# Interleaving a down product with the up products of the unit two ahead, in a float32 gated MLP behind a dynamic convolution

## The chip, the cores and the metric

The kernel runs on one core of a Trainium2 chip. The metric is the device time of one execution in microseconds (us). A core has TensorE (PE in the profile, with its weight loads listed as PEld), VectorE (DVE), ScalarE (ACT), GpSimd (POOL) and SyncE (SP, which here only issues DMAs). Each engine works through its own instructions in order; semaphores tie the engines together.

## The reference

Two steps on 4 x 4096 tokens of width 192, all in float32. First a convolution whose weights are computed for each token: 8 heads, 7 taps, weights by a softmax over the taps. Then a gated MLP with 1536 hidden columns.

```python
w = softmax(weight_gen, axis=-1)              # [4, 4096, 8, 7]
attn[b, s, head] = sum_k w[b, s, head, k] * x[b, s - 6 + k, head]     # 24 columns a head
x = attn.reshape(16384, 192)
gate = 1.0 / (1.0 + np.exp(-(x @ w_gate)))    # [16384, 1536]
val = x @ w_val
out = gate * val @ w_out                      # [16384, 192]
```

## The kernel before

Products are made to float32 accuracy from operands split into a high and a low part (float32r): `a_hi`, `a_lo`, `w1_hi`, `w1_lo` and so on. The 16384 tokens are 32 **tiles** of 512 tokens; two tiles make a **pair** (16 pairs). For each tile the 1536 hidden columns are 12 **units** of 128 (`FC = 12`). So the program has 384 units. The first two pairs and the last are written out; the pairs between are a hardware loop.

For a unit, PE makes a **gate** product and a **val** product (`up_half`, L761), each five matmuls of 512 columns (three over the first 128 rows of x, two over the packed last 64), into one of three PSUM banks `up_ps`, used in turn. ACT takes the sigmoid of the gate product (`sig`, L386). DVE multiplies it with val (`hid`, L553). ACT rounds that to `h_hi` (L391); DVE subtracts for `h_lo` (L557). Then PE makes the unit's **down** product (`down`): for each of four blocks of 128 tokens one matmul of 384 columns with `h_hi` as weights (L791; w_out's high and low part side by side) and one of 192 columns with `h_lo` (L794). It accumulates in `y_ps` over the 12 units of a tile. After the last one ACT copies `y_ps` in halves (`copy_y`, L401) and DVE adds the high and low columns.

PE runs two units ahead: iteration `k` issues gate and val of unit `k + 2`, then down of unit `k`. Four waits tie this together. Gate of unit `k + 2` waits for `hid` of unit `k`; val of unit `k + 2` for the sigmoid of unit `k + 1`, since it takes over that gate's bank; down of `k` waits for `h_lo` of `k`; and the first gate of a tile waits for that tile's `a_hi`, `a_lo` and `a_rem`. The last come from the convolution (DVE, 14 steps a tile): the result is transposed, by PE for the first five tiles (`turn`, L739 and L742, through the bank `turn_ps`, which is free for the second part when DVE has made `a_lo` of the first), by DVE and 24 DMAs from SP for the other 27 (`flip`, `shuffle`).

ACT's order for a unit is the sigmoid, then `h_hi` when `hid` is there. Once for each pair but the last it also takes an exponential for the softmax of the pair ahead (`exp`, L360): at unit 3 of a pair in the loop, unit 7 of the second pair, unit 12 of the first. Exponential and sigmoid need different function tables, so the built program has an `ACT_TABLE_LOAD` ahead of the exponential and another ahead of the next sigmoid; casts need none.

Of the kernel before, what the change touches and what calls it, by code (L numbers as in the profile page):

```python
# [12 lines left out]
P = 128  # L13


def dynamic_conv_glu_kernel(nc, x, weight_gen, w_gate, w_val, w_out, out):
# [49 lines left out]
    with ExitStack() as ctx:  # L66
        def sb(name, shape, dt):
            return ctx.enter_context(nc.sbuf_tensor(name, shape, dt))
# [13 lines left out]
        w2_raw = sb("w2_raw", [P, FC, D], F32)  # L82
        w2_parts = sb("w2_parts", [P, FC, 2, D], F32R)

        spark = sb("spark", [P, 1], F32)
        top = sb("top", [P, 2 * TI, H], F32)
        total = sb("total", [P, 2 * TI, H], F32)
        share = sb("share", [P, 2 * TI, H], F32)
# [19 lines left out]
        h_lo = [sb(f"h_lo{i}", [P, N], F32R) for i in range(HB)]  # L108
        y_parts = sb("y_parts", [P, TI, 2, D], F32)
        y = [sb(f"y{i}", [P, TI, D], F32) for i in range(2)]  # L110

        def bank(name):
            return ctx.enter_context(nc.psum_tensor(name, [P, 512], F32))
# [41 lines left out]
        y_half_done = sem("y_half_done")  # L155
        y_copied = sem("y_copied")
        y_done = sem("y_done")
        y_tail_done = sem("y_tail_done")
        stored = [sem(f"stored{i}") for i in range(2)]

# [83 lines left out]
        def _(sp):  # L244
# [94 lines left out]
            for pair in range(PAIRS - 3, PAIRS):  # L339
                pair_steps(pair)  # L340
            for half in range(2):
                sp.wait_ge(y_tail_done, half + 1)
# [13 lines left out]
        def _(act):  # L356
# [36 lines left out]
            def copy_y(pair, i, half):  # L393
# [5 lines left out]
                else:  # L399
                    act.wait_ge(y_part_done, FC * (t + 1))  # L400
                act.copy(y_parts[:, 2 * half:2 * half + 2].rearrange("p i a d -> p i (a d)"),  # L401
                         y_ps[:, 2 * half:2 * half + 2, 0:2 * D]).then_inc(y_copied, 1)

            def w1_parts_hi(q):
                cols = slice(2 * q * P, (2 * q + 2) * P)
                act.wait_ge(w1_loaded[[low <= 2 * q < past for low, past in GROUPS].index(True)], 96)
                act.copy(w1_hi[:, :, :, cols], w1_raw[:, :, :, cols]).then_inc(w1_hi_done, 1)
# [19 lines left out]
            def tiles(pair, last):  # L427


                first = isinstance(pair, int) and pair == 0  # L430
                for k in range(2, 2 * FC + 2):
                    s = 2 * FC * pair + k
                    there = k < 2 * FC or not last
                    if there:
                        sigmoid(s, k)
                    if first and k % FC == FC - 1:
                        a_parts_hi((k + 1) // (2 * FC), (k + 1) // FC % 2, 1)
                    exp_at = {0: EXP_AT_FIRST, 1: EXP_AT_SECOND}[pair] if static(pair) and pair < 2 else EXP_AT
                    if k == exp_at and not last:
                        exp(pair + 1)  # L440
                    if k % FC == 1:
                        copy_y(pair, k // FC - 1, 0)
                    if there:
                        hidden_hi(s, k)
                    if k % FC == 1:
                        copy_y(pair, k // FC - 1, 1)
                    if first and k in (3, 5):
                        w1_parts_hi(4 + (k - 3) // 2)
                    for half in range(1 if first else 2):
                        if k == turn_at(pair, half):  # L450
# [6 lines left out]
            with nc.Fori(2, PAIRS - 1, engines=[act.engine], hint_back_edge=True) as pair:  # L457
                tiles(pair, False)
            tiles(PAIRS - 1, True)

        @block.vector
        def _(dve):
# [255 lines left out]
            tiles(PAIRS - 2, False)  # L718
            tiles(PAIRS - 1, True)
            dve.wait_ge(stored[1], 16 * (PAIRS - 1))  # L720
            for half in range(2):
                blocks = slice(2 * half, 2 * half + 2)
                dve.wait_ge(y_copied, 2 * (TILES - 1) + half + 1)
                dve.tensor_tensor(y[1][:, blocks], y_parts[:, blocks, 0], y_parts[:, blocks, 1], ALU.add)\
                    .then_inc(y_tail_done, 1)

        @block.tensor
        def _(pe):
            def turn(pair, i, half):


                t = 2 * pair + i
                pe.wait_ge(conv_step, CONV * (t + 1))
                bank = turn_bank(pair, i, half)
                if bank is turn_ps:
                    wait(pe, a_lo_done, APARTS * t + half)
# [42 lines left out]
                for g in range(2):  # L779
                    up_half(0, 0, 0, g, range(3, 5))  # L780

            def down(pair, k):

                j = k % FC
                t = 2 * pair + k // FC
                pe.wait_ge(h_lo_done, 2 * FC * pair + k + 1)
                for b in range(TI):
                    if j == 0 and b % 2 == 0:
                        wait(pe, y_copied, 2 * (t - 1) + b // 2 + 1)
                    cols = slice(b * P, (b + 1) * P)  # L790
                    pe.matmul(y_ps[:, b, 0:2 * D], h_hi[k % HB][:, cols],  # L791
                              w2_parts[:, j].rearrange("p a d -> p (a d)"),
                              start=(j == 0), stop=False, skip_group_check=True)
                    mm = pe.matmul(y_ps[:, b, 0:D], h_lo[k % HB][:, cols], w2_parts[:, j, 0],  # L794
                                   start=False, stop=(j == FC - 1), skip_group_check=True)
                    if j == FC - 1 and b == 1:
                        mm.then_inc(y_half_done, 1)
                mm.then_inc(y_part_done, 1)

            def warm():  # L800

# [1 line left out]
                          start=True, stop=True, skip_group_check=True)  # L803

            pe.wait_ge(w1_hi_done, 1)
            for n in range(CONV - 8, CONV):
                pe.wait_ge(conv_step, n)
                for _ in range(2):
                    warm()
# [7 lines left out]
            def tiles(pair, last):  # L817

                first = isinstance(pair, int) and pair == 0
                for k in range(2 * FC):  # L820
                    ahead = k + 2
                    if not (last and ahead >= 2 * FC):
# [46 lines left out]
```

## Time and profile before

| | us |
|---|---|
| Median of 3 runs | 1363.15 (1363.05 to 1363.18) |
| The profiled execution, its own time | 1362.98 |
| Its span in the trace | 1361.2 |
| PE busy | 1342.8 (99% of the span) |
| DVE busy | 1025.1 (75%) |
| ACT busy | 600.3 (44%) |

The span runs from the first to the last recorded instruction; 1.8 us of the execution's time lie outside it. Matmuls overlap in the records, so the time that one costs is read from start to start, not from its duration.

### The profile page before, as it was taken

To read this page: it belongs to the slowest core of one execution; us is meant where nothing else is said; L and a number is where in the kernel's file an instruction comes from. 1 tells how busy PE (TensorE), PEld (TensorE's weight loads), DVE (VectorE), ACT (ScalarE), POOL (GpSimd) and SP (SyncE) were. 2 spreads that over 40 slices of the span, in tenths; PEclk is the share of its full clock that TensorE was granted. 3 is DMA by queue.
4 is the path that set the end of the run, shared out by engine and by line. 5 is a ranking of instruction groups with operands and counts; after the bars stand their busy time and mean duration, and the time that the engine had idled before them with its cause. 6 is when DMAs were issued, how large, how long until landed. Compare 5 with 4: busy or idle time off the path is not lost.

```text
span 1361.2 us, 20097 instructions
## 1 busy us (share of the span) xinstructions
PE 1342.8 (99%) x6958; PEld 1167.2 (86%) x6958; DVE 1025.1 (75%) x1479; ACT 600.3 (44%) x957; POOL 0.7 (0%) x6
## 2 busy tenths in 40 slices
PE   6999999999999999999999999999999999999998
PEld 4888888888888888888888888888888888888887
DVE  8887877777777778777787777787777777777743
ACT  4544444444543445444354443544444454344443
POOL 0000000000000000000000000000000000000000
PEclk9999999999999999999999999999999999999999
DMA  7110111201112111121011111111120111101000
GB/s 227 37 41 20 41 37 53 59 20 47 55 40 59 23 46 53 40 59 52 20 53 49 47 52 23 53 47 47 52 58 21 46 56 40 52 22 46 20 13 24
DMA packets 109361, 63.00 MB, mean 46 GB/s; under 512 B 95136, under 2 KB 100124, under 8 KB 109336
## 3 DMA queue, kind: packets, MB, share of 16 engines
q1 hardware_dynamic: 109238, 62.38, 16.1%
q10 hardware_dynamic: 98, 0.30, 0.1%
q8 instruction: 14, 0.23, 0.1%
q14 instruction: 11, 0.09, 0.0%
HBM read 39.43 MB, written 12.58 MB: 38 GB/s over the span
## 4 chain that ended last, share of the span: by engine, by line
PE 96%; SPq 1%; DVE 1%; issue 1%; DMA 0%; ACT 0%; ACTq 0%; DVEq 0%
PE up_ps L761 65%; PE y_ps L791 21%; PE y_ps L794 10%; SPq L298 1%; PE y_ps L802 0%; DMA x_in<-in_x_dram 0%; SPq L304 0%; DVE tap_x L218 0%; ACT sig L386 0%; DMA turned_rem<-flip_rem 0%; DVE acc L223 0%; DVE hid L553 0%; DVE x_in L563 0%; DVE h_lo L557 0%; PE turn_ps L739 0%
## 5 line engine op out<-in xcount | busy, mean ns | idle before, releaser
L553 DVE TENSOR_TENSOR hid<-up_ps,sig 128x512 f32<-128x512 f32 x384 | 265.6, 692 | 269.0 <-PE up_ps L761 114.8
L791 PE MATMUL y_ps<-w_parts,h_hi 128*128 128x384 f32 x1536 | 460.0, 354 | 0.0
L391 ACT CAST h_hi<-hid 128x512 fp32r<-128x512 f32 x384 | 237.9, 620 | 444.3 <-DVE hid L553 430.1
L794 PE MATMUL y_ps<-w_parts,h_lo 128*128 128x192 f32 x1536 | 384.8, 251 | 0.0
L386 ACT ACTIVATE sig<-up_ps 128x512 f32<-128x512 f32 x384 | 230.4, 600 | 258.5 <-PE up_ps L761 258.1
L761 PE MATMUL up_ps<-a_hi,w_hi 128*128 128x512 f32 x768 | 310.8, 405 | 0.9 <-ACT a_hi L376 0.5
L794 PEld LDWEIGHTS y_ps<-w_parts,h_lo 128*128 128x128 f32 x1536 | 292.5, 190 | 14.7
L761 PE MATMUL up_ps<-a_lo,w_hi 128*128 128x512 f32 x768 | 303.5, 395 | 0.0
L761 PE MATMUL up_ps<-a_rem,w_hi 128*128 128x512 f32 x768 | 303.5, 395 | 0.0
L761 PE MATMUL up_ps<-a_hi,w_lo 128*128 128x512 f32 x768 | 303.4, 395 | 0.0
L791 PEld LDWEIGHTS y_ps<-w_parts,h_hi 128*128 128x128 f32 x1536 | 288.4, 188 | 16.6 <-DVE h_lo L557 0.2
L557 DVE TENSOR_TENSOR h_lo<-hid,h_hi 128x512 fp32r<-128x512 f32 x384 | 264.2, 688 | 48.8 <-ACT h_hi L391 45.5
L761 PE MATMUL up_ps<-a_rem,w_lo 128*128 128x512 f32 x768 | 300.5, 391 | 0.0
L218 DVE TENSOR_TENSOR tap_x<-x_in,taps 128x768 f32<-128x768 f32 x192 | 182.3, 950 | 0.0
L761 PEld LDWEIGHTS up_ps<-a_rem,w_lo 128*128 128x128 f32 x768 | 144.0, 188 | 35.8
L761 PEld LDWEIGHTS up_ps<-a_rem,w_hi 128*128 128x128 f32 x768 | 143.6, 187 | 35.9 <-DVE a_rem L544 0.3
L761 PEld LDWEIGHTS up_ps<-a_lo,w_hi 128*128 128x128 f32 x768 | 143.9, 187 | 32.8
L761 PEld LDWEIGHTS up_ps<-a_hi,w_hi 128*128 128x128 f32 x768 | 144.2, 188 | 19.5 <-DVE w_lo L568 0.8
L761 PEld LDWEIGHTS up_ps<-a_hi,w_lo 128*128 128x128 f32 x768 | 145.4, 189 | 16.8
L223 DVE TENSOR_TENSOR acc<-acc,tap_x 128x768 f32<-128x768 f32 x160 | 151.8, 949 | 0.0
L401 ACT COPY y_parts<-y_ps 128x768 f32<-128x768 f32 x64 | 51.2, 802 | 35.2 <-PE y_ps L794 35.2
L218 DVE TENSOR_TENSOR acc<-x_in,taps 128x768 f32<-128x768 f32 x32 | 30.4, 949 | 0.2 <-DMA x_in<-in_x_dram 0.2
(47 smaller groups left out, 322.5 us busy)
## 6 DMA issues: line engine op xcount, KB each, us to landing
x_in<-in_x_dram SPq DMA_DIRECT2D x30, 960.0 KB
out_dram<-y SPq DMA_DIRECT2D x31, 384.0 KB, 2.3
turned_main<-flip_main SPq DMA_DIRECT2D x432, 16.0 KB, 1.8
gen<-in_weight_gen_dram SPq DMA_DIRECT2D x16, 224.0 KB, 4.6
turned_rem<-flip_rem SPq DMA_DIRECT2D x216, 16.0 KB, 1.8
w_raw<-in_moe_w_out_dram SPq DMA_DIRECT2D x1, 1152.0 KB, 6.4
w_raw<-in_moe_w_gate_dram SPq DMA_DIRECT2D x6, 128.0 KB, 6.5
w_raw<-in_moe_w_val_dram SPq DMA_DIRECT2D x6, 128.0 KB, 6.6
```

Source lines behind the costliest of these rows:

```text
L218: return eng.tensor_tensor(dst[:, rows].rearrange("p i (h g) -> p i h g", h=H), heads[:, rows], weights[:, rows].unsqueeze(3).to_broadcast ...
L223: return eng.tensor_tensor(dst[:, rows], acc[:, rows, cols], tap[:, rows, cols], ALU.add)
L298: sp.dma_start(turned_main[c * BLK:(c + 1) * BLK].rearrange("p (b q j) -> p b q j", b=TI, j=BLK)[:, :, q], flip_main[q * BLK:(q + 1) * BLK ...
L386: act.activation(sig[k % 2][:], gate_ps(k)[:], ACT.Sigmoid).then_inc(sig_done, 1)
L391: act.copy(h_hi[k % HB][:], hid[k % 2][:]).then_inc(h_hi_done, 1)
L401: act.copy(y_parts[:, 2 * half:2 * half + 2].rearrange("p i a d -> p i (a d)"), y_ps[:, 2 * half:2 * half + 2, 0:2 * D]).then_inc(y_copied, 1)
L553: dve.tensor_tensor(hid[k % 2][:], val_ps(k)[:], sig[k % 2][:], ALU.mult).then_inc(hid_done, 1)
L557: dve.tensor_tensor(h_lo[k % HB][:], hid[k % 2][:], h_hi[k % HB][:].bitcast(F32), ALU.subtract).then_inc(h_lo_done, 1)
L761: mm = pe.matmul(ps[:], w, a[:], start=(n == 0), stop=(n == 4))
L791: pe.matmul(y_ps[:, b, 0:2 * D], h_hi[k % HB][:, cols], w2_parts[:, j].rearrange("p a d -> p (a d)"), start=(j == 0), stop=False, skip_gro ...
L794: mm = pe.matmul(y_ps[:, b, 0:D], h_lo[k % HB][:, cols], w2_parts[:, j, 0], start=False, stop=(j == FC - 1), skip_group_check=True)
```

## The change

PE no longer makes a whole val product and then a whole down product. It takes them in turns: one matmul of val, a down block (384 and 192 columns), the next of val, the next block, and so on; val's fifth matmul comes last. Counts and sizes of matmuls stay. On ACT the `h_hi` of a unit goes ahead of the exponential, and both halves of `y_ps` are copied ahead of `h_hi`. In the first pair the transposes of the next tile's first part move from behind val to between gate and val. The transpose of a tile's first part waits for 13 of its 14 convolution steps, and two of the 16 filler matmuls at the start go. In the last unit ACT copies only the low columns of each block and DVE adds block by block out of PSUM. `spark`, a buffer of 4 bytes a partition, is declared last, which moves all buffers that were declared behind it.

```diff
-        spark = sb("spark", [P, 1], F32)
         top = sb("top", [P, 2 * TI, H], F32)
...
         y = [sb(f"y{i}", [P, TI, D], F32) for i in range(2)]
+
+        spark = sb("spark", [P, 1], F32)
...
+            def copy_last_y(b):
+
+                act.wait_ge(y_block_done, b + 1)
+                wait(act, y_done, TILES - 1)
+                act.copy(y_parts[:, b, 1], y_ps[:, b, D:2 * D]).then_inc(y_block_copied, 1)
+
...
                     exp_at = {0: EXP_AT_FIRST, 1: EXP_AT_SECOND}[pair] if static(pair) and pair < 2 else EXP_AT
+                    if k % FC == 1 and there:
+                        for half in range(2):
+                            copy_y(pair, k // FC - 1, half)
+                    if there:
+                        hidden_hi(s, k)
                     if k == exp_at and not last:
                         exp(pair + 1)
-                    if k % FC == 1:
-                        copy_y(pair, k // FC - 1, 0)
-                    if there:
-                        hidden_hi(s, k)
-                    if k % FC == 1:
-                        copy_y(pair, k // FC - 1, 1)
...
-            for half in range(2):
-                blocks = slice(2 * half, 2 * half + 2)
-                dve.wait_ge(y_copied, 2 * (TILES - 1) + half + 1)
-                dve.tensor_tensor(y[1][:, blocks], y_parts[:, blocks, 0], y_parts[:, blocks, 1], ALU.add)\
-                    .then_inc(y_tail_done, 1)
+            for b in range(TI):
+                dve.wait_ge(y_block_copied, b + 1)
+                dve.tensor_tensor(y[1][:, b], y_ps[:, b, 0:D], y_parts[:, b, 1], ALU.add).then_inc(y_tail_done, 1)
...
-                pe.wait_ge(conv_step, CONV * (t + 1))
+                pe.wait_ge(conv_step, CONV * (t + 1) - 1 + half)
...
-            for n in range(CONV - 8, CONV):
+            for n in range(CONV - 8, CONV - 1):
...
-                        up_half(2 * FC * pair + ahead, (ahead // FC) % 2, ahead, 0)
-                        if first and ahead == FC - 1:
-                            turn(0, 1, 1)
-                        if first and ahead == 2 * FC - 1:
-                            turn(1, 0, 1)
-                        up_half(2 * FC * pair + ahead, (ahead // FC) % 2, ahead, 1)
-                    for half in range(1 if first else 2):
-                        if ahead == turn_at(pair, half) and not by_dma(pair, 1):
-                            turn(pair, 1, half)
-                        elif ahead == FC + turn_at(pair, half) and not by_dma(pair + 1, 0):
-                            turn(pair + 1, 0, half)
+                        up_half(s, i, ahead, 0)
+                        for half in range(2):
+                            if first and ahead == turn_at(0, half):
+                                turn(0, 1, half)
+                            if first and ahead == FC + turn_at(0, half):
+                                turn(1, 0, half)
...
-                    down(pair, k)
+                    for b in range(TI):
+                        if there:
+                            up_half(s, i, ahead, 1, range(b, b + 1))
+                        down_block(pair, k, b)
+                    if there:
+                        up_half(s, i, ahead, 1, range(TI, TI + 1))
...
```

`down_block` is the body of `down` for one block: at block 0 it waits for `h_lo`, at a tile's first unit blocks 0 and 2 wait for the copies of `y_ps` as before.

The first place is on PE, the last unit that has both an up and a down product; `h_hi0` and `h_lo0` belong to the down product, `up_ps2` is the bank of the val product. Before:

```order
L761 MATMUL up_ps2<-a_hi1,w1_hi 128x512 [waits sig_done]
L761 MATMUL up_ps2<-a_hi1,w1_lo 128x512
L761 MATMUL up_ps2<-a_lo1,w1_hi 128x512
L761 MATMUL up_ps2<-a_rem1,w1_hi 128x512
L761 MATMUL up_ps2<-a_rem1,w1_lo 128x512
L791 MATMUL y_ps<-w2_parts,h_hi0 128x384 [waits h_lo_done]
L794 MATMUL y_ps<-w2_parts,h_lo0 128x192
L791 MATMUL y_ps<-w2_parts,h_hi0 128x384
```

And in the changed kernel, right behind val's first matmul:

```order
L799 MATMUL y_ps<-w2_parts,h_hi0 128x384 [waits h_lo_done]
L802 MATMUL y_ps<-w2_parts,h_lo0 128x192
L769 MATMUL up_ps2<-a_hi1,w1_lo 128x512
L799 MATMUL y_ps<-w2_parts,h_hi0 128x384
L802 MATMUL y_ps<-w2_parts,h_lo0 128x192
L769 MATMUL up_ps2<-a_lo1,w1_hi 128x512
L799 MATMUL y_ps<-w2_parts,h_hi0 128x384
L802 MATMUL y_ps<-w2_parts,h_lo0 128x192
L769 MATMUL up_ps2<-a_rem1,w1_hi 128x512
L799 MATMUL y_ps<-w2_parts,h_hi0 128x384
L802 MATMUL y_ps<-w2_parts,h_lo0 128x192
L769 MATMUL up_ps2<-a_rem1,w1_lo 128x512
```

Val's last matmul has moved behind the four blocks of down, and the wait for `h_lo` stands four matmuls of val earlier.

The second place is on ACT, units 3 and 4 of a pair in the loop, from the sigmoid of unit 3 on. Before:

```order
L386 ACTIVATE sig<-up_ps 128x512 [waits gate_done]
L359 REGISTER_ALU
L360 ACT_TABLE_LOAD
L360 ACTIVATE expo<-expo 128x448 [waits less_top]
L167 REGISTER_ALU [waits hid_done]
L391 CAST h_hi<-hid 128x512 [waits y_part_done]
L385 REGISTER_ALU
L386 ACT_TABLE_LOAD
L386 ACTIVATE sig<-up_ps 128x512 [waits gate_done]
```

And in the changed kernel:

```order
L389 ACTIVATE sig<-up_ps 128x512 [waits gate_done]
L170 REGISTER_ALU [waits hid_done]
L394 CAST h_hi<-hid 128x512 [waits y_part_done]
L362 REGISTER_ALU
L363 ACT_TABLE_LOAD
L363 ACTIVATE expo<-expo 128x448 [waits less_top]
L388 REGISTER_ALU
L389 ACT_TABLE_LOAD
L389 ACTIVATE sig<-up_ps 128x512 [waits gate_done]
```

The wait for `hid` of unit 3 now stands ahead of both table loads, and so ahead of all that the sigmoid of unit 4 needs.

The third place is on PE in the first pair, unit 10, whose gate goes to `up_ps2`; `turn_ps` takes the transposed first part of the second tile. Before:

```order
L761 MATMUL up_ps2<-a_rem0,w1_lo 128x512
L761 MATMUL up_ps0<-a_hi0,w1_hi 128x512 [waits sig_done]
L761 MATMUL up_ps0<-a_hi0,w1_lo 128x512
L761 MATMUL up_ps0<-a_lo0,w1_hi 128x512
L761 MATMUL up_ps0<-a_rem0,w1_hi 128x512
L761 MATMUL up_ps0<-a_rem0,w1_lo 128x512
L739 MATMUL turn_ps<-ident,attn_main 128x128 [waits a_lo_done,conv_step]
```

And in the changed kernel:

```order
L769 MATMUL up_ps2<-a_rem0,w1_lo 128x512
L747 MATMUL turn_ps<-ident,attn_main 128x128 [waits a_lo_done,conv_step]
L747 MATMUL turn_ps<-ident,attn_main 128x128 x3
L769 MATMUL up_ps0<-a_hi0,w1_hi 128x512 [waits sig_done]
L799 MATMUL y_ps<-w2_parts,h_hi2 128x384 [waits h_lo_done]
```

The transposes have moved ahead of val; those of the second part (`attn_rem`) stay one unit later between gate and val in both kernels.

## Rows read from the trace of the kernel before

**Rows 1.** The page: busy time of each engine, and the granted TensorE clock by slices.
```profile
...
PE 1342.8 (99%) x6958; PEld 1167.2 (86%) x6958; DVE 1025.1 (75%) x1479; ACT 600.3 (44%) x957; POOL 0.7 (0%) x6
...
PEclk9999999999999999999999999999999999999999
...
```

**Rows 2.** The last two of PE's four waits: us in total, times, longest.
```profile
...
PE turn_ps L742 <- DVE a_lo L537: 0.3, 2, 0.2
PE up_ps L761 <- DVE a_rem L531: 0.3, 1, 0.3
```

**Rows 3.** Timeline of PE, units 3 to 5 of one pair: start us, us, instruction.
```profile
...
615.28 0.41 PE L761 MATMUL up_ps<-a_hi,w_hi 128*128 128x512 f32 x1
...
616.46 0.40 PE L761 MATMUL up_ps<-a_hi,w_hi 128*128 128x512 f32 x1
616.69 0.39 PE L761 MATMUL up_ps<-a_hi,w_lo 128*128 128x512 f32 x1
...
617.39 0.39 PE L761 MATMUL up_ps<-a_rem,w_lo 128*128 128x512 f32 x1
617.62 0.34 PE L791 MATMUL y_ps<-w_parts,h_hi 128*128 128x384 f32 x1
...
618.74 0.41 PE L761 MATMUL up_ps<-a_hi,w_hi 128*128 128x512 f32 x1
618.99 0.40 PE L761 MATMUL up_ps<-a_hi,w_lo 128*128 128x512 f32 x1
...
622.21 0.41 PE L761 MATMUL up_ps<-a_hi,w_hi 128*128 128x512 f32 x1
...
```

**Rows 4.** Timeline of ACT in the same stretch, with the exponential.
```profile
...
616.66 0.60 ACT L386 ACTIVATE sig<-up_ps 128x512 f32<-128x512 f32 x1 [0.91 <-PE up_ps L761]
617.28 1.28 ACT L360 ACT_TABLE_LOAD   x1
618.57 0.58 ACT L360 ACTIVATE expo<-expo 128x448 f32<-128x448 f32 x1
619.05 0.60 ACT L391 CAST h_hi<-hid 128x512 fp32r<-128x512 f32 x1
619.68 1.28 ACT L386 ACT_TABLE_LOAD   x1
620.97 0.60 ACT L386 ACTIVATE sig<-up_ps 128x512 f32<-128x512 f32 x1
...
642.87 0.62 ACT L391 CAST h_hi<-hid 128x512 fp32r<-128x512 f32 x1 [1.34 <-DVE hid L553]
...
```

**Rows 5.** Timeline of DVE in the same pair: products, and a tile's last part.
```profile
...
617.88 0.69 DVE L553 TENSOR_TENSOR hid<-up_ps,sig 128x512 f32<-128x512 f32 x1 [0.44 <-issue]
...
642.14 0.69 DVE L553 TENSOR_TENSOR hid<-up_ps,sig 128x512 f32<-128x512 f32 x1 [0.71 <-ACT sig L386]
...
644.33 0.69 DVE L531 TENSOR_TENSOR a_rem<-turned_rem,a_rem 64x512 fp32r<-64x512 f32 x1
...
```

**Rows 6.** Timeline of DVE in the first pair, around its first transposed tile.
```profile
...
56.21 0.69 DVE L553 TENSOR_TENSOR hid<-up_ps,sig 128x512 f32<-128x512 f32 x1 [1.07 <-ACT sig L386]
...
58.20 0.68 DVE L537 TENSOR_TENSOR a_lo<-turn_ps,a_hi 128x512 fp32r<-128x512 f32 x1
...
```

**Rows 7.** Timeline of PE there.
```profile
...
59.03 0.41 PE L742 MATMUL turn_ps<-ident,attn_rem 128*128 128x128 f32 x2 [0.16 <-DVE a_lo L537]
...
```

**Rows 8.** All waits: a tile's last part against its DMA.
```profile
...
ACT a_rem L371 <- DMA turned_rem<-flip_rem: 4.8, 4, 2.0
...
```

**Rows 9.** Timeline of all engines at the end of the program.
```profile
...
1353.03 0.39 PE L761 MATMUL up_ps<-a_rem,w_lo 128*128 128x512 f32 x1
...
1355.63 0.44 PE L791 MATMUL y_ps<-w_parts,h_hi 128*128 128x384 f32 x1
...
1356.49 1.50 ACT L401 COPY y_parts<-y_ps 128x768 f32<-128x768 f32 x2 [1.63 <-PE y_ps L794]
...
1357.39 1.19 DVE L724 TENSOR_TENSOR y<-y_parts 128x384 f32<-128x384 f32 x2 [1.81 <-ACT y_parts L401]
...
```

More of the change, by code:

```diff
@@ L157, in dynamic_conv_glu_kernel @@
         y_done = sem("y_done")
+        y_block_done = sem("y_block_done")
+        y_block_copied = sem("y_block_copied")
         y_tail_done = sem("y_tail_done")
@@ L341, in _ @@
             for half in range(2):
-                sp.wait_ge(y_tail_done, half + 1)
+                sp.wait_ge(y_tail_done, 2 * (half + 1))
                 sp.dma_start(out_rows[:, (SPAN - TI + 2 * half) * D:(SPAN - TI + 2 * half + 2) * D],
@@ L459, in _ @@
             tiles(PAIRS - 1, True)
+            for b in range(TI):
+                copy_last_y(b)
         @block.vector
@@ L780, in first_up, with down_block @@
                     up_half(0, 0, 0, g, range(3, 5))
-            def down(pair, k):
+            def down_block(pair, k, b):
                 j = k % FC
                 t = 2 * pair + k // FC
[L786 to L798, printed above, removed]
+                if b == 0:
+                    pe.wait_ge(h_lo_done, 2 * FC * pair + k + 1)
+                if j == 0 and b % 2 == 0:
+                    wait(pe, y_copied, 2 * (t - 1) + b // 2 + 1)
+                cols = slice(b * P, (b + 1) * P)
+                pe.matmul(y_ps[:, b, 0:2 * D], h_hi[k % HB][:, cols],
+                          w2_parts[:, j].rearrange("p a d -> p (a d)"),
+                          start=(j == 0), stop=False, skip_group_check=True)
+                mm = pe.matmul(y_ps[:, b, 0:D], h_lo[k % HB][:, cols], w2_parts[:, j, 0],
+                               start=False, stop=(j == FC - 1), skip_group_check=True)
+                if static(pair) and pair == PAIRS - 1 and k == 2 * FC - 1:
+                    mm.then_inc(y_block_done, 1)
+                elif j == FC - 1 and b == 1:
+                    mm.then_inc(y_half_done, 1)
+                elif b == TI - 1:
+                    mm.then_inc(y_part_done, 1)
             def warm():
@@ L821, in tiles @@
                     ahead = k + 2
-                    if not (last and ahead >= 2 * FC):
+                    s = 2 * FC * pair + ahead
+                    i = (ahead // FC) % 2
+                    there = not (last and ahead >= 2 * FC)
+                    if there:
                         if ahead % FC == 0:
@@ L826, in tiles @@
                             pe.wait_ge(w1_lo_done, ahead // 2 + 1)
-                        up_half(2 * FC * pair + ahead, (ahead // FC) % 2, ahead, 0)
-                        if first and ahead == FC - 1:
-                            turn(0, 1, 1)
-                        if first and ahead == 2 * FC - 1:
-                            turn(1, 0, 1)
-                        up_half(2 * FC * pair + ahead, (ahead // FC) % 2, ahead, 1)
-                    for half in range(1 if first else 2):
-                        if ahead == turn_at(pair, half) and not by_dma(pair, 1):
-                            turn(pair, 1, half)
-                        elif ahead == FC + turn_at(pair, half) and not by_dma(pair + 1, 0):
-                            turn(pair + 1, 0, half)
+                        up_half(s, i, ahead, 0)
[4 more added lines that the diff above has]
+                                turn(1, 0, half)
                     if first and k % W2_SPLIT == 0 and k < FC:
                         pe.wait_ge(w2_lo_done, k // W2_SPLIT + 1)
-                    down(pair, k)
+                    for b in range(TI):
+                        if there:
+                            up_half(s, i, ahead, 1, range(b, b + 1))
+                        down_block(pair, k, b)
+                    if there:
+                        up_half(s, i, ahead, 1, range(TI, TI + 1))
+                    for half in range(2):
+                        if not first and ahead == turn_at(pair, half) and not by_dma(pair, 1):
+                            turn(pair, 1, half)
+                        if not first and ahead == FC + turn_at(pair, half) and not by_dma(pair + 1, 0):
+                            turn(pair + 1, 0, half)
             tiles(0, False)
```

## The prediction

> **What bounds the kernel now.** I read the page's busy times first: PE is busy for 1342.8 us of a span of 1361.2, DVE for 75%, ACT for 44%, at a granted clock of full speed in every slice [rows 1]. Then PE's waits: behind its first matmuls it waited 0.6 us in all [rows 2]. So PE's own rate sets the time, and a change can act in two ways: by another time from start to start of its matmuls, or by new waits.
>
> The timeline of PE gives the rate [rows 3]. A unit takes 3.47 us (from 615.28 to 618.74 and to 622.21). Its five gate matmuls take 1.18, its five val matmuls 1.16, its eight down matmuls 1.12. A 512-column matmul behind another takes 0.23 (616.46 to 616.69), the first behind a 192-column one 0.25 (618.74 to 618.99).
>
> The other engines follow PE with slack, and the change spends that slack. So the timelines of ACT and DVE [rows 4, 5] are read for distances: from val's last matmul to `hid` 0.49 (617.39 to 617.88), from `hid` to `h_hi` 0.73 (642.14 to 642.87), from a cast to a table load 0.63 (619.05 to 619.68), from a load to what it is for 1.29 (617.28 to 618.57, 619.68 to 620.97).
>
> **The steady rate.** The same 18 matmuls a unit stand in another order. What differs is who follows whom. Before, one 512-column matmul of a unit stands ahead of a 384-column one; after, four do. That place takes 617.39 to 617.62, where the four val matmuls ahead of it take 0.93, 0.2325 each. At 0.01 us the rows of one unit can't say more than that it is 0.22 to 0.23; gate at 1.18 with the 0.02 of its first taken off against val at 1.16 says the same. I take 0.005 less at three more places in some 380 units: 5 us gained, between nothing and 8. The 192-column matmuls cost the one behind them 0.02 (0.25 against 0.23), whether that is a 512 or not; there are four in a unit either way, so that cost stays.
>
> **The waits that the order adds.** Val's last matmul now comes 0.25 ahead of the next unit's gate instead of 1.35, so `val` and with it `hid`, `h_hi` and `h_lo` of each unit are 1.1 us later against PE; and `h_lo` is wanted 0.93 (four val matmuls) earlier. In most units that is covered. Call the start of an iteration 0: `hid` of the val just made starts at 0.24, `h_hi` at 0.97, `h_lo` is done some 2.3 to 2.6 in; the gate that needs `hid` comes at 3.47, the down that needs `h_lo` at 3.47 + 1.41. If DVE falls behind by over 2 us that cover is gone, and each lost tenth costs 38 us over the program; DVE's work for a unit is 2.7 us on average, so it doesn't.
>
> Two places are not covered. The first is **the exponential**, 15 times. Walk it in the times of before [rows 3 to 5], gate of unit 3 at 615.28. Val's last matmul of unit 3 moves from 617.39 to 618.49. `hid` starts at 618.98, `h_hi` at 619.71. Now both table loads and the exponential stand behind it: first load at 620.34, exponential at 621.63, second load 0.59 later (0.58 is its duration) at 622.22, sigmoid of unit 4 at 623.51 to 624.11. Before, that sigmoid ended at 621.57. Val of unit 5 needs its bank and is due at 622.21 + 1.18 = 623.39. From the end of a DVE result to a waiting matmul it takes 0.15 (58.20 + 0.68 to 59.03 [rows 6, 7]). So PE waits until 624.26, 0.87 each time, 0.9 with the restart: 15 times 0.9 is 13.5 us. The bounds: nothing, if the loads ran ahead of the cast; 1.1 each (16 us) if a restart costs more. I take 13.5, since every distance has a row. Behind it in line stand down of unit 3 and gate of unit 6, all shifted alike; ACT and DVE catch up in the next unit.
>
> The trace shows 1.29 from a load to its function, so a switch costs just that. The Trainium skill, "ScalarE: Activation LUTs", in "What ACT_TABLE_LOAD costs", gives 1283 ns for the load, which agrees, and about 1380 ns more for a drain, which no row here shows. By that page each of the two switches would take 2.66, and the wait would be 3.6 instead of 0.9: 41 us more.
>
> The second is **the first pair's transposes**, twice (units 10 and 22, for the second and third tile). The second part waits for `a_lo` of the first through `turn_ps`; before, it came 0.16 too early already [rows 7]. `a_lo` came 1.99 behind `hid` of unit 10 (56.21 to 58.20 [rows 6]), because ACT takes `a_hi` behind `h_hi`. Now `hid` starts at 0.24 in iteration 9, `a_lo` is done at 0.24 + 1.99 + 0.68 = 2.91, and PE gets there at 1.18. With 0.15 to restart that is 1.9, less the 0.16 of before: 1.7 twice, 3.4 us. Moving the first part's transposes ahead doesn't help, since `h_hi`, not the transposes, is what ACT takes first.
>
> **A tile's last part.** Before, `a_rem` was done 2.88 behind `hid` of unit 10 (642.14 to 644.33 + 0.69 [rows 5]). Now that is 3.12 into an iteration of 3.47: 0.35 to spare, 0.2 with the restart. So 27 tiles are just covered. Four of them are set by the DMA instead (ACT waited 4.8 us for them [rows 8]), and one held PE up for 0.3 [rows 2]. The flips that start those DMAs move 1.1 later with `hid`: between 0 and 4 x 1.1; I take 1.5.
>
> **The ends.** Two filler matmuls fewer let the first transposes start up to 2 x 0.23 earlier; what they wait for (the 13th step) is there: 0.5 gained. At the end, down of the last unit starts 2.60 behind val's last matmul (1353.03 to 1355.63 [rows 9]), which now comes behind four blocks, 1.12 later: 1.1 lost. From there the copies (1.50) and adds (1.19, to 1358.58) give way to a last copy of 192 columns and an add of one block: 0.4 each by the size, from 1.39 behind that start to 2.25 instead of 2.95: 0.7 gained. `spark` moves others by 4 bytes; casts and products of buffers ahead of it and behind it show no difference I could price, so nothing, whatever hides it.
>
> The sum, on the profiled execution's 1362.98: -5 + 13.5 + 3.4 + 1.5 - 0.5 + 1.1 - 0.7 = +13.3, so 1376.3. The median of the runs is 0.2 higher. I predict 1376.
>
> **The rivals.** One: no gain in the rate. The rows' 0.005 is at their resolution. Then 1381.
>
> Two, on the other side: weight loads run further ahead once long matmuls stand on both sides of the short ones, and the 0.02 behind each 192-column matmul goes: 4 x 0.02 x 384 = 31 us, so 1345. It decides from 14 us on, so already if half of them go. Against it: the 512 behind a 192 pays it before (618.74 to 618.99 [rows 3]), with four more long ones behind. The Trainium skill, "TensorE: Matmul & The Clock Gate", "Step-by-step: what each phase is for", says that PE pulls weight loads ahead of running matmuls within a window of 64; by that rule such a gain would be possible, and that row speaks against more than one load ahead.
>
> Three: the exponential's wait doesn't come, because ACT doesn't need its second load there or runs it early: 1376 - 13.5 = 1363, no change. Against it: before, the sigmoid's load stood right behind the cast [rows 4].
>
> Four: the 0.2 to spare for `a_rem` is not there. If it misses by 0.1 to 0.4 at 27 tiles, 3 to 10 us more: 1379 to 1386.
>
> Five: each table switch drains, 1376 + 41 = 1417.
>
> **How the numbers follow.** My forecast 0.57; one 0.15; two 0.07; three 0.08; four 0.10; five 0.03. The forecast's own range is 1371 to 1381. With one and four the range is 1368 to 1387; two, three and five stay outside. Within 0.2% (2.7 us, about what a measurement of this kernel can tell from no change) lies three: 0.08. Faster is two and a little of three: 0.09. Slower 0.83.
>
> **What would show it.** PE's waits should list 15 waits of 0.8 to 1.0 for ACT's `sig`, two of about 1.8 for `a_lo` at the second transposes, and one of 1.2 for `h_lo` at the end. In the timeline `hid` should start 0.24 behind the next gate. The unit away from these places should take 3.45 to 3.47; 3.40 or less would be rival two, over 3.48 something I don't see. No wait for `sig` would make the forecast wrong at its largest term; waits for `a_rem` at all 27 tiles would be rival four.

## The result and the profile after

The changed kernel takes 1382.21 us (median of four runs, 1382.01 to 1382.59), the kernel before 1363.16 beside it: a ratio of 1.0139, 95% interval 1.0122 to 1.0157. That is 19 us slower; the forecast was 13, and 1382.2 lies above its own range (1371 to 1381) and inside the wide one (1368 to 1387). The profiled execution took 1382.14 us with a span of 1380.3, 19.1 longer than before.

The page after, busy times and granted clock (these answer to [rows 1]):

```profile
PE 1343.8 (97%) x6956; PEld 1166.7 (85%) x6956; DVE 1021.6 (74%) x1481; ACT 575.3 (42%) x959; POOL 0.7 (0%) x6
...
PEclk9999999999999999999999999999999999999999
```

PE is busy as long as before, at full clock, in a longer span: the time went into PE's waits. They are listed in the next view of the changed kernel, all waits of PE (us in total, times, longest), where there were four before [rows 2].

```profile
PE y_ps L813 <- DVE acc L226: 12.9, 1, 12.9
PE up_ps L769 <- ACT sig L389: 11.1, 15, 0.8
PE turn_ps L750 <- DVE a_lo L547: 3.5, 2, 1.8
PE up_ps L769 <- DVE a_rem L541: 3.0, 3, 1.6
PE y_ps L799 <- DVE h_lo L567: 1.1, 1, 1.1
PE turn_ps L747 <- DVE attn_main L226: 0.6, 2, 0.3
PE up_ps L769 <- DVE w_lo L578: 0.5, 1, 0.5
PE y_ps L799 <- ACT y_parts L404: 0.3, 1, 0.3
```

The first line is the start of the program, which is as before. The second is the exponential, 15 times; the third the first pair's transposes, twice; the fourth a tile's last part; the fifth the end.

The chain behind one exponential, in the timeline of the changed kernel (start us, us, instruction, idle before; it answers to [rows 3 to 5], one unit of the same pair):

```profile
628.53 0.42 PE L769 MATMUL up_ps<-a_rem,w_lo 128*128 128x512 f32 x1
...
628.79 0.40 PE L769 MATMUL up_ps<-a_hi,w_hi 128*128 128x512 f32 x1
...
629.04 0.69 DVE L563 TENSOR_TENSOR hid<-up_ps,sig 128x512 f32<-128x512 f32 x1 [0.43 <-issue]
...
629.84 0.62 ACT L394 CAST h_hi<-hid 128x512 fp32r<-128x512 f32 x1 [2.42 <-DVE hid L563]
...
630.48 1.28 ACT L363 ACT_TABLE_LOAD   x1
...
631.78 0.58 ACT L363 ACTIVATE expo<-expo 128x448 f32<-128x448 f32 x1
...
632.38 1.28 ACT L389 ACT_TABLE_LOAD   x1
...
633.17 0.40 PE L769 MATMUL up_ps<-a_rem,w_lo 128*128 128x512 f32 x1
633.67 0.60 ACT L389 ACTIVATE sig<-up_ps 128x512 f32<-128x512 f32 x1
...
634.32 0.50 PE L769 MATMUL up_ps<-a_hi,w_hi 128*128 128x512 f32 x1 [0.75 <-ACT sig L389]
```

Read it from the top: val's last matmul, the next gate 0.26 behind it, `hid` 0.25 behind that gate, the cast, then load, exponential, load and sigmoid without a gap. PE has issued everything up to 633.17 and then stands until the sigmoid has emptied the bank that the next val takes over. It starts that val at 634.32, where 633.40 was due (0.23 behind the matmul at 633.17).

The first pair's second transposes in the changed kernel (timeline; it answers to [rows 6, 7]):

```profile
57.44 0.69 DVE L563 TENSOR_TENSOR hid<-up_ps,sig 128x512 f32<-128x512 f32 x1 [2.00 <-issue]
...
58.16 0.62 ACT L394 CAST h_hi<-hid 128x512 fp32r<-128x512 f32 x1 [3.29 <-DVE hid L563]
58.69 0.58 ACT L379 CAST a_hi<-turn_ps 128x512 fp32r<-128x512 f32 x1
...
59.42 0.68 DVE L547 TENSOR_TENSOR a_lo<-turn_ps,a_hi 128x512 fp32r<-128x512 f32 x1
...
60.26 0.41 PE L750 MATMUL turn_ps<-ident,attn_rem 128*128 128x128 f32 x2 [1.75 <-DVE a_lo L547]
```

And the end of the changed kernel (it answers to [rows 9]):

```profile
1372.88 0.41 PE L769 MATMUL up_ps<-a_rem,w_lo 128*128 128x512 f32 x1
...
1375.51 0.44 PE L799 MATMUL y_ps<-w_parts,h_hi 128*128 128x384 f32 x1 [1.10 <-DVE h_lo L567]
...
1376.08 1.17 ACT L411 COPY y_parts<-y_ps 128x192 f32<-128x192 f32 x4 [1.35 <-PE y_ps L802]
...
1376.50 1.15 DVE L733 TENSOR_TENSOR y<-y_ps,y_parts 128x192 f32<-128x192 f32 x4 [1.04 <-ACT y_parts L411]
...
```

For the ledger I measured in both traces the time from each unit's first gate matmul to the next unit's, all 384 of them, and took the differences:

| place | forecast us | measured us |
|---|---|---|
| steady rate, some 355 units | -5 | -3.0 |
| the exponentials (13 units in the loop by 1.01, pair 0's by 1.45, pair 1's by 0.85) | +13.5 | +15.4 |
| first pair's transposes (units 10, 11, 22, 23) | +3.4 | +4.1 |
| a tile's last part late (three tiles by 0.46, 1.27, 1.20) | +1.5 | +2.9 |
| start | -0.5 | -0.7 |
| end | +0.4 | +0.3 |
| sum | +13.3 | +19.1 (by the spans; rounded rows) |

Away from these places most units take 3460.0 ns, where they took 3466.7; over 355 units that is 2.4 us. The rest of the 3.0 comes from shorter stretches at another length: ten units of the first pair took 3480.0 ns before, and most of the last 35 take 3446.7 in the changed kernel.

### The profile page after: what moved, and what is told of

Read it like the earlier page. It is cut to its first block, busy times and chain, and to the rows that moved or that the text cites. A ratio compares the mean times of both kernels' runs of the same rounds, so it can differ in the third digit from the quotient of the medians.

```text
span 1380.3 us, 20100 instructions
## 1 busy us (share of the span) xinstructions
PE 1343.8 (97%) x6956; PEld 1166.7 (85%) x6956; DVE 1021.6 (74%) x1481; ACT 575.3 (42%) x959; POOL 0.7 (0%) x6
## 4 chain that ended last, share of the span: by engine, by line
PE 86%; ACT 4%; SPq 3%; DVE 3%; issue 2%; DMA 1%; ACTq 0%; DVEq 0%
PE up_ps L769 59%; PE y_ps L799 18%; PE y_ps L802 9%; SPq L301 2%; ACT L389 1%; ACT L363 1%; SPq L307 1%; DVE hid L563 1%; ACT sig L389 1%; ACT expo L363 1%; DVE acc L226 0%; DVE tap_x L221 0%; DMA turned_rem<-flip_rem 0%; DMA x_in<-in_x_dram 0%; ACT h_hi L394 0%
## 5 line engine op out<-in xcount | busy, mean ns | idle before, releaser
L799 PE MATMUL y_ps<-w_parts,h_hi 128*128 128x384 f32 x1536 | 518.1, 338 | 1.4 <-DVE h_lo L567 1.1
L802 PEld LDWEIGHTS y_ps<-w_parts,h_lo 128*128 128x128 f32 x1536 | 287.9, 187 | 63.8
L769 PE MATMUL up_ps<-a_hi,w_hi 128*128 128x512 f32 x768 | 304.5, 397 | 14.6 <-ACT sig L389 11.1
L769 PE MATMUL up_ps<-a_rem,w_lo 128*128 128x512 f32 x768 | 312.0, 406 | 0.0
L769 PE MATMUL up_ps<-a_hi,w_lo 128*128 128x512 f32 x768 | 310.9, 405 | 0.0
L769 PE MATMUL up_ps<-a_rem,w_hi 128*128 128x512 f32 x768 | 310.1, 404 | 0.0
L799 PEld LDWEIGHTS y_ps<-w_parts,h_hi 128*128 128x128 f32 x1536 | 293.1, 191 | 19.0 <-DVE h_lo L567 1.3
L769 PE MATMUL up_ps<-a_lo,w_hi 128*128 128x512 f32 x768 | 308.5, 402 | 0.0
L389 ACT ACTIVATE sig<-up_ps 128x512 f32<-128x512 f32 x384 | 227.5, 592 | 1.2 <-PE up_ps L769 0.7
L769 PEld LDWEIGHTS up_ps<-a_rem,w_hi 128*128 128x128 f32 x768 | 144.0, 188 | 18.2 <-DVE a_rem L554 0.3
```

The lines of the kernel that those rows point to most:

```text
L389: act.activation(sig[k % 2][:], gate_ps(k)[:], ACT.Sigmoid).then_inc(sig_done, 1)
L769: mm = pe.matmul(ps[:], w, a[:], start=(n == 0), stop=(n == 4))
L799: pe.matmul(y_ps[:, b, 0:2 * D], h_hi[k % HB][:, cols], w2_parts[:, j].rearrange("p a d -> p (a d)"), start=(j == 0), stop=False, skip_gro ...
```

## The experiments

My theory was the one on record, with the waits as listed. The rivals: the exponential behind the cast costs this by itself, without the other order; the last part is late through DVE and ACT and not through its DMAs; the small buffer's place matters, which the forecast had at nothing.

**The exponential put back ahead of `hid`'s high part, all else as changed.**

```diff
+                    if k == exp_at and not last:
+                        exp(pair + 1)
                     if k % FC == 1 and there:
...
                     if there:
                         hidden_hi(s, k)
-                    if k == exp_at and not last:
-                        exp(pair + 1)
```

> The changed kernel with the exponential put back ahead of h_hi; all else of the change stays. If the order on ACT makes the 15 waits for the sigmoid (a table load, the exponential and a second load all behind h_hi), they go: 15 units are back from 4.47 us to some 3.46, 15.4 us less in all, so 1366.8. Rival: val ending 1.1 us later is enough by itself to make the sigmoid late, whatever the order: then it stays at 1382.

Measured: 1366.32 us (ten runs, 1362.39 to 1367.28), ratio 1.0006 [0.9992, 1.0021]. The 15 waits for `sig` are gone, the units with an exponential take 3.46. The profiled execution, 1367.28, is 14.9 below that of the changed kernel at the same unit of 3460.0 ns. So the exponential's term is real and is some 15 us.

**The exponential alone put behind, in the kernel before.**

```diff
-                    if k == exp_at and not last:
-                        exp(pair + 1)
                     if k % FC == 1:
                         copy_y(pair, k // FC - 1, 0)
                     if there:
                         hidden_hi(s, k)
+                    if k == exp_at and not last:
+                        exp(pair + 1)
```

> The kernel before with one edit: the exponential behind h_hi. If only the two edits together cost (val ends 1.1 us earlier here, so the sigmoid behind the exponential ends at about 623.0 in the times of before and is due at 623.39), PE doesn't wait and the time is that of before, 1363.2, within 1. Rival: the order on ACT costs by itself, as the changed kernel's 15 waits: 1376 to 1379.

Measured: 1364.86 us (1364.56 to 1365.59), ratio 1.0011 [1.0001, 1.0020]. All waits of PE behind the first, in this kernel:

```profile
PE up_ps L761 <- DVE a_rem L531: 1.0, 1, 1.0
PE turn_ps L739 <- DVE attn_rem L223: 0.8, 1, 0.8
PE up_ps L761 <- ACT a_hi L376: 0.5, 1, 0.5
PE turn_ps L742 <- DVE a_lo L537: 0.3, 2, 0.2
```

None is for `sig`, and no exponential of the loop lengthens its unit. In the old order val ended 1.1 us earlier against PE, and that covered the two table loads. Neither half of the change costs the 15 us; the two together do. The time is still 1.7 us above the forecast, elsewhere: in pair 1 the late `hid` holds up the convolution on DVE, the transposes wait 0.8 for `attn_rem`, and the exponential's unit takes 4.91 us for 3.91; near the end the wait for `a_rem` grew from 0.3 to 1.0.

**`spark` declared at its old place, all else as changed.**

```diff
+        spark = sb("spark", [P, 1], F32)
         top = sb("top", [P, 2 * TI, H], F32)
...
-        spark = sb("spark", [P, 1], F32)
```

> The changed kernel with the 4-byte buffer declared where it stood before, so that all buffers behind it are moved back. If the place of buffers is worth nothing: 1382.2, within 1, and the same start to start times of matmuls. Rival: the 8.5 ns that a unit has gained come from the place of the buffers that PE reads, not from the order: then the 3 us are lost and it is 1385.

Measured: 1380.66 us (1380.17 to 1380.81), ratio 1.0124 [1.0104, 1.0145], below both forecasts. The waits are those of the changed kernel; the unit is 3453.6 ns in place of 3460.0. So the small buffer was not free: it cost some 1.6 us here.

**The first pair's first transposes moved behind val and down, with the exponential ahead.**

```diff
-                        for half in range(2):
-                            if first and ahead == turn_at(0, half):
-                                turn(0, 1, half)
...
+                        if first and ahead == FC - 1:
+                            turn(0, 1, 1)
...
-                    for half in range(2):
-                        if not first and ahead == turn_at(pair, half) and not by_dma(pair, 1):
+                    for half in range(1 if first else 2):
+                        if ahead == turn_at(pair, half) and not by_dma(pair, 1):
                             turn(pair, 1, half)
```

> The first of these kernels, and in the first pair the transposes of a tile's first part stand behind val and down again. If the place between gate and val delays val of that unit, and by that hid, h_hi, a_hi and a_lo, for which the second part's transposes wait, each of the two places gets 1.1 us cheaper: 2.2 us less than the first of these kernels, 1364.6. Rival: only that ACT takes h_hi before a_hi counts, and the place of the transposes is worth the 0.3 of their own wait at most: 0.6 less, 1366.2.

Measured: 1361.45 us (ten runs, 1360.76 to 1365.12), ratio 0.9986 [0.9975, 0.9996]. The wait for `a_lo` fell from 3.5 to 2.6, and units 10, 11, 22 and 23 from 20.0 to 18.2 together. So the place between gate and val costs 1.9 us over both tiles, near the 2.2 of the forecast and not the rival's 0.6; most of the wait for `a_lo` stays. (The medians of this run and of the first experiment lie 4.9 us apart, but both have timed runs in two groups, of which more below; the profiled executions lie 2.8 apart.)

**The changed kernel again,** to see whether its unit is always 3460.0.

> The changed kernel once more, on the chip of the next three. If a unit's 3460.0 ns belongs to the kernel: 1382.2 within 0.5, and 3460.0 again. Rival: an execution settles at one of several levels by chance (the kernel with the buffer put back had 3453.6): then times spread over some 3 to 4 us and the profiled one may show another level.

Measured: 1382.57 us (1381.69 to 1383.00), ratio 1.0136 [1.0121, 1.0151]. Its timeline, the first gate matmul of four units (16 units from the first to the second, 23 from the third to the fourth):

```profile
240.56 0.39 PE L769 MATMUL up_ps<-a_hi,w_hi 128*128 128x512 f32 x1
...
295.71 0.39 PE L769 MATMUL up_ps<-a_hi,w_hi 128*128 128x512 f32 x1
...
300.21 0.40 PE L769 MATMUL up_ps<-a_hi,w_hi 128*128 128x512 f32 x1
...
379.79 0.40 PE L769 MATMUL up_ps<-a_hi,w_hi 128*128 128x512 f32 x1
```

55.15 / 16 is 3.447; 79.58 / 23 is 3.460. The timed runs spread over 1.3 us and not over 3 to 4, but one execution of one program has units of two lengths, 13 ns apart, and went from the one to the other at an exponential's wait. Behind each later exponential of this run it was 3.460 again.

**Both edits: exponential ahead and `spark` at its old place.**

> The exponential ahead of h_hi again and the 4-byte buffer declared where it stood before. If the place of buffers sets the level, a unit takes 3453.6 ns and it is 2.4 us (384 times 6.4 ns) under the kernel with the exponential ahead alone: 1363.9. Rival: the level is chance: 3460.0 or 3453.6 either way, and the median within 1 of 1366.3.

Measured: 1364.83 us (1364.56 to 1365.35), ratio 1.0006 [0.9998, 1.0015]. Its timeline, two gates 259 units apart:

```profile
303.25 0.39 PE L768 MATMUL up_ps<-a_hi,w_hi 128*128 128x512 f32 x1
...
1197.66 0.39 PE L768 MATMUL up_ps<-a_hi,w_hi 128*128 128x512 f32 x1
```

894.41 / 259 is 3453.3 ns. Before, with `spark` at the same place, it was 3466.7 (894.39 for 258 units):

```profile
303.28 0.41 PE L761 MATMUL up_ps<-a_hi,w_hi 128*128 128x512 f32 x1
...
1197.67 0.41 PE L761 MATMUL up_ps<-a_hi,w_hi 128*128 128x512 f32 x1
```

So at one place of the buffers, in these two executions, the new order takes 13.4 ns a unit less, 5.0 us over the 371 units that no wait touches. That is the size of the forecast's first term. It is split otherwise than forecast (means over 210 units of each trace): the three 384-column matmuls that stood behind a 192 fall from 197 to 172 ns each, and the ten of 512 columns together take 67 ns more.

**In the first pair, `a_hi` and `a_lo` ahead of `h_hi` and `hid`,** with the exponential ahead and `spark` last. The core of the edit:

```diff
+                    if first and k in (TURN_FIRST, FC + TURN_FIRST):
+                        a_parts_hi(k // FC, 1 - k // FC, 0)
...
+                        if first and j == TURN_FIRST:
+                            a_parts_lo(i, 1 - i, 0)
                         hidden(s, k)
```

> The exponential ahead of h_hi, and in the first pair ACT takes a_hi of the second and third tile ahead of h_hi of that unit, DVE a_lo ahead of hid. If the second part's transposes wait for a_lo only because these stand behind h_hi and hid, both waits of 1.75 go and units 11 and 23 are back from 5.63 to 4.05: 3.1 less than with the exponential ahead alone, 1363.2. Rival: the late val delays them by another way (the convolution, the transposes): no change, 1366.3.

Measured: 1360.36 us (twelve runs, 1358.90 to 1363.79), ratio 0.9975 [0.9963, 0.9987]. Units 11 and 23 fell from 5.63 to 3.70, so 3.9 us; the waits for `a_lo` are gone. The cause was the order on ACT and DVE: `a_hi` stands behind an `h_hi` that is now late, as the prediction had it, and `a_lo` behind `hid`; the edit moved both, so their shares are not shown. Its timeline, two gates 283 units apart:

```profile
237.27 0.39 PE L773 MATMUL up_ps<-a_hi,w_hi 128*128 128x512 f32 x1
...
1212.67 0.39 PE L773 MATMUL up_ps<-a_hi,w_hi 128*128 128x512 f32 x1
```

975.40 / 283 is 3446.7 ns. The exponential-ahead kernel, whose order in this stretch is the same, had 3460.0 in its profiled execution. Over 283 units the 13.3 ns are 3.8 us. The timed runs of kernels with `spark` last and no exponential's wait come in two groups 3 to 4 us apart (1358.9 to 1360.8 and 1362.6 to 1363.8 here), which would be the two lengths; a timed run leaves no trace, so that is inferred.

Two lengths are not special to the new order or to `spark`'s new place. Of the 74 timed runs of the kernel before that were taken beside these kernels 58 took 1362.4 to 1364.4 and 16 took 1366.5 to 1368.0, at the same granted clock. Its trace has a second length too, between two gates 10 units apart in the first pair:

```profile
61.57 0.41 PE L761 MATMUL up_ps<-a_hi,w_hi 128*128 128x512 f32 x1
...
96.37 0.41 PE L761 MATMUL up_ps<-a_hi,w_hi 128*128 128x512 f32 x1
```

34.80 / 10 is 3480.0 ns, where later units took 3466.7; 13.3 ns over 300 units would be the 4 us.

**All waits mended:** the last edit, `spark` at its old place, the flips of a tile one iteration earlier (at `j == 4`), and the last unit's val in one piece ahead of down.

> The last kernel, and: DVE's flips of a tile one unit earlier, the last unit's val in one piece ahead of down, the 4-byte buffer where it stood before. If the three waits for a_rem come from flips that start 1.1 us later against PE, and the 1.1 for h_lo at the end from val's last matmul behind the blocks, both go: 2.9 + 1.1 less, 1359.2, and with a unit at 3453.6 ns 1356.8. That is below the kernel before. Rival: the late a_rem is the DMA's own lateness, which an earlier flip doesn't cure: 1361 to 1362.

Measured: 1356.51 us (1356.27 to 1356.99), ratio 0.9946 [0.9933, 0.9958]; the unit is 3453.3 ns. All waits of PE behind the first, in this kernel:

```profile
PE up_ps L772 <- DVE w_lo L579: 0.5, 1, 0.5
PE turn_ps L750 <- DVE attn_main L225: 0.5, 2, 0.3
PE up_ps L772 <- DVE a_rem L542: 0.3, 1, 0.3
```

So of the changed kernel's 20.1 us of waits behind the first all but 1.3 go by the order on ACT, DVE and PE. The waits for `w_lo` and `attn_main` stay, and units 10 and 22 still take 4.39 us.

**`spark` last, alone, in the kernel before.**

```diff
-        spark = sb("spark", [P, 1], F32)
         top = sb("top", [P, 2 * TI, H], F32)
...
         y = [sb(f"y{i}", [P, TI, D], F32) for i in range(2)]
+
+        spark = sb("spark", [P, 1], F32)
```

> The kernel before with one edit: the small buffer spark declared last, so that the buffers behind it move by 4 bytes; the order of all instructions is as before. Theory A (in my traces the time of a unit depends on the order of the matmuls and on where the buffers lie together, and holds until PE is next held up): the unit leaves 3466.7 ns, by 6.7 ns either way, about 370 times: 1360.7 or 1365.7 us. Theory B (spark's place matters in the new order alone): 3466.7 ns and 1363.3 us, as before.

Measured: 1355.31 us (1355.07 to 1355.83), ratio 0.9936 [0.9923, 0.9949]. Theory B fell, and A had the size far too small: 8.3 us of gain by the medians, 7.2 by the spans of the profiled executions. Its timeline, two gates 300 units apart:

```profile
184.46 0.41 PE L762 MATMUL up_ps<-a_hi,w_hi 128*128 128x512 f32 x1
...
1218.46 0.41 PE L762 MATMUL up_ps<-a_hi,w_hi 128*128 128x512 f32 x1
```

1034.00 / 300 is 3446.7 ns, 20.0 less than before, with every instruction in its old order. Spread over the unit's 18 matmuls this is a few ns at most of them (means over 210 units of each trace: first gate 253 for 250, second 229 for 235, fifth 224 for 231, first down 171 for 178), up and down; none of them holds it all.

**The flips alone one iteration earlier, in the changed kernel.**

```diff
-                if j == 5 and (i == 0 or there(1)):
+                if j == 4 and (i == 0 or there(1)):
```

> The changed kernel with one edit: DVE starts the flips, and with them the DMAs that a tile's last part waits for, one iteration earlier (at j = 4 in place of 5). My theory (those DMAs start 1.1 us later than before and set the three tiles at which PE waited for a_rem): the waits for a_rem, 3.0 us in all, and about 0.3 of restarts go: 1382.3 - 2.9 = 1379.4 us; the exponentials' 15 waits stay at 4.47 us a unit. Rival (a_rem is late because DVE and ACT are, hid being 1.1 us later): the waits stay, 1382.3 us.

Measured: 1379.77 us (1379.04 to 1380.05), ratio 1.0115 [1.0101, 1.0130], 2.4 to 2.8 below the changed kernel. The waits for `a_rem` fell from 3.0 us in three to 0.7 in one. So the last part was late mostly through its DMAs, which start with the flips; what keeps the 0.7 is not shown.

**The mended version with `spark` last.**

> The mended version (the interleaved order without its waits) with spark declared last, as in the changed kernel. Theory A (with spark last the unit has two levels, 3446.7 and 3460.0 ns, between which it can change only where PE is held up; with spark at its old place only 3453.3): 1356.5 us minus or plus 2.4, so single runs at about 1354 or about 1359, and the trace shows one or both levels. Theory B (the level follows from the order alone): 3453.3 ns and 1356.5 us in every run.

Measured: 1354.81 us (six runs: five from 1354.35 to 1354.94, one at 1358.61), ratio 0.9939 [0.9926, 0.9952]. The trace (1354.35) has 3446.7 ns from 65 us on. Theory A holds: the level of the mended version moves with `spark`, and a single run can lie some 4 us higher.

**The kernel before with `spark` 16 columns wide at its old place,** of which one is used.

```diff
-        spark = sb("spark", [P, 1], F32)
+        spark = sb("spark", [P, 16], F32)
...
-            act.activation(spark[:], spark[:], ACT.Exp)
+            act.activation(spark[:, 0:1], spark[:, 0:1], ACT.Exp)
...
-            dve.memset(spark[:], 0.0).then_inc(spark_set, 1)
+            dve.memset(spark[:, 0:1], 0.0).then_inc(spark_set, 1)
```

> The kernel before with spark at its old place but 16 columns wide, of which the first alone is used. In the build, spark of one column pushes the buffers behind it by 32 bytes (the transposed tile then lies at byte 162464 of a partition, 32 beyond a multiple of 64; with spark last at 162432), spark of 16 columns by 64 (162496). Theory A (what counts is whether those buffers start at a multiple of 64 bytes): the unit is 3446.7 ns, as with spark declared last, and the time 1355.3 us. Theory B (it is one particular distance between buffers, or another multiple): another time for the unit, 3453.3 to 3466.7 ns, 1358 to 1363.5 us.

Measured: 1352.95 us (1352.62 to 1353.62), ratio 0.9917 [0.9903, 0.9931], the fastest of all. Its timeline, two gates 300 units apart:

```profile
184.13 0.42 PE L761 MATMUL up_ps<-a_hi,w_hi 128*128 128x512 f32 x1
...
1216.13 0.42 PE L761 MATMUL up_ps<-a_hi,w_hi 128*128 128x512 f32 x1
```

1032.00 / 300 is 3440.0 ns. So a multiple of 64 bytes isn't the rule: two placements that both keep it give 3446.7 and 3440.0. Both beat the odd 32 in the old order. Theory A fell as stated, and B had the wrong band; which buffers or which distance count stays open.

## Why the prediction was right, and where not

The sign, the places and the causes of the waits were right, the size a third too small. Of the 5.8 us that the sum missed, the ledger puts 2.0 at the steady rate, 1.9 at the exponentials, 1.4 at a tile's last part and 0.7 at the first pair. The measured time lies next to rival one's 1381, but not by its cause: there was a gain in rate, of 3.0 us.

**The exponential** was right in mechanism and place: 15 waits of 0.75 for `sig`, most steps within 0.03 us of the walk (`hid` 0.25 behind the gate for 0.24; cast to load 0.64 for 0.63; loads to functions 1.30 and 1.29). Two steps were not, and nearly cancel: the cast came 0.80 behind `hid` for 0.73, and PE started 0.05 behind the sigmoid's end, where the 0.15 had been read behind a result of DVE. So it is partly luck that PE was 0.92 late for 0.87. Restarting cost 0.09 more (1.01 in all), where I had added 0.03; that is 1.4 us over the 13 units of the loop. Pair 0's unit lost 1.45, with 0.3 of it a wait of down for ACT's copy of the sums, which nothing in the prediction priced. The trace has 1.30 from a load's start to its function, so rival five falls. The Trainium skill, "ScalarE: Activation LUTs", in "What ACT_TABLE_LOAD costs", gives 1283 ns for the load, which the 1.28 agrees with; of the drain that it adds, no run here shows anything.

**The steady rate** met its number at the buffers' old place, 13.4 ns a unit and 5.0 us for the 5 forecast. That is in part luck: the 0.005 us behind it was at the resolution of its rows, and the next term shows that the same order gives nothing at the new place. In the changed kernel 6.7 ns were left in most units, 3.0 us in all. Rivals one and two, no gain and a gain of half of 31 us or more, both fall.

**The small buffer** is the term that was priced without a measurement of what it moves: "nothing", argued from casts and products that showed no difference. In the build a buffer of one column takes 32 bytes of a partition, not 4, and it shifts the transposed tile and the hidden parts, which PE streams and loads. In the new order with its waits that cost 1.6 to 1.9 us, and in the old order it gains 8.3. I looked for the price in the wrong engines. That also says what the order is worth: with `spark` last the mended order takes 1354.8 and the old one 1355.3, both at a unit of 3446.7 ns, so the 5 us of gain belong to one placement and not to the order as such.

**The first pair** was right in cause and a fifth too small: 4.1 for 3.4. The waits are 1.75 for the 1.8 named as a sign, and units 11 and 23 lost 1.57 for the 1.7 forecast. Units 10 and 22 lost 0.5 each besides, 0.3 of it a wait for `attn_main`, which the prediction didn't have and which the fourth experiment gives back. That moving the first part's transposes ahead doesn't help was right as far as it went: it costs, 1.9 us for both tiles in that experiment, which the sum had at nothing.

**A tile's last part** was right in cause and half in size: 2.9 for 1.5. The prediction spread the 1.1 over four tiles and took less than half; two tiles took it whole, at 1.2 and 1.3, one by 0.5. Rival four, a wait at all 27 tiles, didn't come: the 0.33 us that the steady units still leave behind `a_rem` held.

**The ends** came as worked out: 1.10 waited for `h_lo`, and the drain shorter by what the smaller copies give.

Open stays why the place of a buffer sets the unit's length, and why the new order with `spark` last lands on 3460 behind an exponential's wait (in the kernel with the flips early it did so 12 times of the 13 in the loop). More placements were not tried, nor the mended order with the placement of the last experiment.

## What to carry to other kernels

When work moves behind other work, walk the distances of each follower to the place where it is wanted; such a walk gave 0.87 us here where 0.92 was measured, for two edits that bring no wait for `sig` apart and cost 15 us together. Read each distance behind the engine that it is for: the two that were off by 0.07 and 0.10 happened to cancel. When a change moves buffers in memory, time the placement alone in the old kernel before the order gets praise or blame. Where one engine is busy for 97% or more, measure the repeat length over hundreds of units: 20 to 27 ns a unit, which no single row can show, were worth more than the whole reordering.

## What the runs showed of the hardware

- The repeat of a unit of 18 matmuls took, within 1 ns, one of 3440.0, 3446.7, 3453.3, 3460.0, 3466.7 or 3480.0 ns wherever no wait held PE up, apart from a unit or two right behind a wait, in all 14 traces. The values lie one or two steps of 6.7 ns apart, and one held for up to 300 units on end. The order of the matmuls and the place of the buffers move it, but do not always fix it.
- One program can have two lengths: the new order with `spark` last 3446.7 and 3460.0, the kernel before 3466.7 and 3480.0. In the traces it changed between them only where PE had been held up. The new order with `spark` at its old place showed 3453.3 alone in its three traces.
- Shifting the buffers behind `spark`, PE's operands among them, by 32 bytes changed the kernel before by 8.3 us, by 64 bytes in place of 32 by 10.6, without a change to any instruction's order (1355.31 and 1352.95 against 1363.58 and 1363.51).
